# Two pairs of sequences in one scan, and a reordered first unit, in a delta-rule attention kernel with two expert layers

### What is the reference?

```python
k_n = k / (np.linalg.norm(k, axis=-1, keepdims=True) + 1e-06)
for t in range(S):
    kt, vt, bt = (k_n[:, :, t], v[:, :, t], beta[:, :, t, None])
    y[:, :, t] = np.einsum('bhd,bhde->bhe', q[:, :, t], state)
    v_old = np.einsum('bhde,bhd->bhe', state, kt)
    state = state + bt[:, :, :, None] * np.einsum('bhd,bhe->bhde', kt, vt - v_old)
```

### What does the change do?

Three things change; the sizes of the inputs and the number of units stay.

**The scan.** A unit now holds one chunk of each pair and, by turns, a second chunk of one pair (`step_of`). Its three chunks are scanned in two groups (`GR = 2`): group 0 is both pairs at once, 768 elements per partition in each handoff, group 1 is the one further chunk, 384 elements. The states of both pairs lie side by side in `st`. The reset at unit 4 is gone.

**The first unit.** The masks are made ahead of `norm` on DVE, and the copies of `sel` behind it. The root on ACT stands in front of the copies of the Gram products, and a bias of 1e-30 takes the place of the maximum on DVE. PE makes the key products of all three thirds first; the query products follow as `scores`. The first block of `warm` has 8 matmuls instead of 14, and `prepare(1)` begins with the first `write` instead of the second `apply`.

**Storage.** `hT` and `yv` of the expert loop lie in `tt` and `sig`.

```diff
+def step_of(q, j):
+    pair = (0, 1, q % 2)[j]
+    done = 3 * (q // 2) + (q % 2) * (2 if pair == 0 else 1)
+    return pair, done + (j == 2)
...
     def scan(q):
         steps = []
-        for j in range(JS):
-            s = q * JS + j
-            if s % (QS * JS):
-                steps.append(("read", s, j))
-            steps += [("apply", s, j), ("write", s, j)]
+        for i in range(GR):
+            s = q * GR + i
+            if s:
+                steps.append(("read", s, i))
+            steps += [("apply", s, i), ("write", s, i)]
         return steps
 
-    order += [("norm", 0, 0)] + [("gram", 0, i) for i in range(3)] + [event for event, _ in prepare(0)[0:5]]
-    order += [("router", 0, 0)] + [("gram", 1, i) for i in range(3)] + [("warm", 0, 14)]
+    order += [("norm", 0, 0)] + [("gram", 0, i) for i in range(3)] + [("scores", 0, i) for i in range(3)]
+    order += [event for event, _ in prepare(0)[0:5]]
+    order += [("router", 0, 0)] + [("gram", 1, i) for i in range(3)] + [("warm", 0, 8)]
...
     for step in scan(0):
-        if step[0:2] == ("apply", 1):
+        if step[0:2] == ("write", 0):
             later = prepare(1)
...
+    def places(i):
+        return range(0, PAIRS * SEQ) if i == 0 else range(PAIRS * SEQ, JU)
+    def width(i):
+        return W4 if i == 0 else WP
+    def state_of(q, i):
+        return slice(0, W4) if i == 0 else slice(q % 2 * WP, (q % 2 + 1) * WP)
...
-                nc.vector.tensor_tensor(z, z, ps_a[:, 0:2, 0:W4], ALU.subtract).then_inc(z_ready, 1)
+                nc.vector.tensor_tensor(z, z, ps_a[:, 0:2, 0:width(i)], ALU.subtract).then_inc(z_ready, 1)
...
-                nc.scalar.activation(ub[:], ps_a[:, 0:2, W4:2 * W4], ACT.Copy).then_inc(u_ready, 1)
+                nc.scalar.activation(ub[:, :, 0:width(i)], ps_a[:, 0:2, 0:width(i)], ACT.Copy).then_inc(u_ready, 1)
...
+        masks_of_rows()
+        masks_of_scores()
         for stage, q, i in order:
             att(stage, q, i)
             mlp(stage, q, i)
             if (stage, q) == ("norm", 0):
-                masks_of_rows()
-            elif (stage, q, i) == ("mask", 0, 0):
-                masks_of_scores()
+                units_of_y1()
...
             if stage == "gram":
+                if q == 0 and i == 0:
+                    act.wait_ge(squares_summed, 1)
+                    act.wait_ge(floor_ready, 1)
+                    nc.scalar.activation(length[:], sq[:], ACT.Sqrt, bias=floor[:, 0:1]).then_inc(root_ready, 1)
...
-                elif q == 0 and i == 0:
-                    act.wait_ge(squares_summed, 1)
-                    nc.scalar.activation(length[:], sq[:], ACT.Sqrt).then_inc(root_ready, 1)
...
+            elif stage == "scores":
+                pe.wait_ge(graw_copied, i + 1)
+                grams(q, i, 1).then_inc(scores_done, 1)
```

More of the change, by code:

```diff
@@ L791, in _ @@
                 nc.vector.scalar_tensor_tensor(
-                    out=yv[:], in0=ps_y[:, 0:DM], scalar=gate[:, 0:1], in1=mine_j[:, 0:DM],
+                    out=yv, in0=ps_y[:, 0:DM], scalar=gate[:, 0:1], in1=mine_j[:, 0:DM],
                     op0=ALU.mult, op1=ALU.add)\
@@ L919, in scan_free, with grams @@
                 pe.wait_ge(pt_ready, min(3 * q + 6, 3 * Q))
+        def grams(q, i, a):
+            banks = gram_banks(q, i)
+            for j in range(2):
+                for g in range(G2):
+                    for h in range(HH):
+                        n, to = ((G2 * j + g, h), (2 * G2 + HH * j + h, g))[a]
+                        for c in range(CG):
+                            part = slice(GP * c, GP * c + D)
+                            last = nc.tensor.matmul(
+                                banks[rows(to), c, n * C:(n + 1) * C], kq[part, q % 2, 2 * i + j, g, h, 0, :],
+                                kq[part, q % 2, 2 * i + j, g, h, a, :], start=True, stop=True)
+            return last
         def att(stage, q, i):
@@ L970, in att @@
             elif stage == "read":
-                s, b = q, q // JS % 2
+                s, unit, b = q, q // GR, q // GR % 2
                 if i == 0:
-                    scan_free(s // JS)
-                pe.wait_ge(st_ready, reads(s))
+                    scan_free(unit)
+                pe.wait_ge(st_ready, writes(s - 1))
+                first = state_of(unit, i).start
                 for a in range(2):
@@ L977, in att @@
                         pe.wait_ge(y_copied, s)
-                    for x in range(SEQ):
+                    for x, place in enumerate(places(i)):
                         for g in range(G2):
@@ L982, in att @@
                                     part, o = slice(GP * c, GP * c + D), x * W2 + g * D
-                                    last = nc.tensor.matmul(
-                                        ps_a[rows(h), 2 * a + c, o:o + D], kq[part, b, SEQ * i + x, g, h, a, :],
-                                        st[part, g, x * W2 + h * D:x * W2 + (h + 1) * D], start=True, stop=True)
+                                    state = st[part, g, first + x * W2 + h * D:first + x * W2 + (h + 1) * D]
+                                    last = nc.tensor.matmul(ps_a[rows(h), 2 * a + c, o:o + D], kq[part, b, place, g, h, a, :],
+                                                            state, start=True, stop=True)
                     last.then_inc((ks_done, q_done)[a], 1)
             elif stage == "apply":
-                s, b = q, q // JS % 2
-                if s % SB:
+                s, unit, b = q, q // GR, q // GR % 2
+                if s:
                     pe.wait_ge(z_ready, reads(s))
                 else:
-                    scan_free(s // JS)
-                for x in range(SEQ):
+                    scan_free(unit)
+                for x, place in enumerate(places(i)):
                     for c in range(CG):
                         for g in range(G2):
-                            n, o = CN * c + G2 * (SEQ * i + x) + g, W4 + x * W2 + c * D
+                            n, o = CN * c + G2 * place + g, x * W2 + c * D
                             for h in range(HH):
@@ L1016, in att @@
                     last.then_inc(s_done, 1)
[L1017 removed]
+                if s == 0:
                     pe.wait_ge(pt_ready, 3)
[L1019 removed]
+                else:
                     pe.wait_ge(q_copied, reads(s))
[L1021 to L1023 removed]
+                for x, place in enumerate(places(i)):
                     for h in range(HH):
                         for c in range(CG):
[L1026 removed]
+                            n, o = CN * c + HH * place + h, x * W2 + c * D
                             for g in range(G2):
@@ L1208 @@
     rows = run_bass_kernel_spmd(nc, [arrays], core_ids=[0]).results[0]["out"]
-    return np.ascontiguousarray(rows.reshape(b // SEQ, nk * JS, SEQ, C, h * d).transpose(0, 2, 1, 3, 4)).reshape(b * s, h * d)
+    result = np.empty((b // SEQ, SEQ, s // C, C, h * d), np.float32)
+    result[pairs, :, chunks] = rows.reshape(nq, JS, SEQ, C, h * d)
+    return result.reshape(b * s, h * d)
```

153 lines of the change are left out of this document (73 added, 80 removed).

### What does the profiler show before the change?

How to read it: one execution, slowest core, us unless ns; L and a number is a source line. 1 busy time by engine, 2 the same in 40 slices (tenths; PEclk the granted TensorE clock), 3 DMA queues, 4 the chain that set the end, 5 groups by cost and what they waited for, 6 DMA issues and landing times.

```text
span 966.6 us, 23070 instructions
## 1 busy us (share of the span) xinstructions
PE 938.2 (97%) x10087; PEld 627.2 (65%) x10087; DVE 450.6 (47%) x1100; ACT 163.6 (17%) x346; POOL 104.8 (11%) x136
## 2 busy tenths in 40 slices
PE   4999999999999999999999999999999999999995
PEld 4965656666666566666666665666555688778874
DVE  7967753767567557536753773212012211112121
ACT  3121211120121121122112211211111121111110
POOL 2010100011010110101010001001001222222221
PEclk9999999999999999999999999999999999999998
DMA  8820004003100400050032000000900125551400
GB/s 352 327 107 11 27 19 148 26 3 107 59 27 2 173 19 1 18 173 2 2 110 82 1 2 34 19 1 24 389 30 2 59 59 203 205 187 44 151 26 28
DMA packets 30299, 78.75 MB, mean 81 GB/s; under 512 B 4072, under 2 KB 20120, under 8 KB 29312
## 3 DMA queue, kind: packets, MB, share of 16 engines
q1 hardware_dynamic: 20112, 61.46, 17.5%
q10 hardware_dynamic: 6912, 9.55, 2.7%
q0 software_dynamic: 3184, 6.39, 2.2%
HBM read 65.34 MB, written 13.00 MB: 81 GB/s over the span
## 4 chain that ended last, share of the span: by engine, by line
PE 94%; DMA 2%; DVE 2%; POOL 1%; issue 0%; SPq 0%; ACT 0%; ACTq 0%; DVEq 0%; POOLq 0%
PE ps L1098 20%; PE ps L1074 19%; PE ps L1085 19%; PE ps L1152 9%; PE ps L1164 9%; PE ps L941 3%; PE ps L983 2%; PE ps L1039 2%; DMA prod<-in_turned_moe_w_out 1%; PE ps L998 1%; PE ps L1013 1%; PE ps L955 1%; PE ps L967 1%; PE ps L1028 1%; PE ps L1045 1%; PE ps L1137 1%
## 5 line engine op out<-in xcount | busy, mean ns | idle before, releaser
L1074 PE MATMUL ps<-xT,shared 128*128 128x384 f32 x576 | 204.9, 492 | 0.7 <-ACT xT L860 0.7
L1085 PE MATMUL ps<-xT,shared 128*128 128x384 f32 x576 | 204.7, 492 | 0.0
L1098 PE MATMUL ps<-wo,prod 128*128 128x393 f32 x576 | 201.7, 500 | 0.0
L693 DVE TENSOR_TENSOR prod<-sig,ps 128x384 f32<-128x384 f32 x96 | 52.8, 553 | 226.8 <-PE ps L1085 226.2
L1098 PEld LDWEIGHTS ps<-wo,prod 128*128 128x128 f32 x576 | 106.1, 190 | 72.6 <-issue 0.6
L1074 PEld LDWEIGHTS ps<-xT,shared 128*128 128x128 f32 x576 | 106.7, 190 | 70.2 <-issue 0.8
L1085 PEld LDWEIGHTS ps<-xT,shared 128*128 128x128 f32 x576 | 106.9, 190 | 69.8
L1152 PEld LDWEIGHTS ps<-xgT,arena 128*128 128x128 f32 x816 | 93.7, 192 | 5.1 <-ACT xgT L888 0.8
L1152 PE MATMUL ps<-xgT,arena 128*128 128x128 f32 x816 | 94.0, 275 | 0.6 <-ACT xgT L888 0.6
L865 ACT ACTIVATE sig<-ps 128x384 f32<-128x384 f32 x96 | 47.2, 491 | 272.1 <-PE ps L1074 272.1
L1164 PE MATMUL ps<-arena,hT 128*128 128x384 f32 x272 | 90.5, 486 | 0.0
(11 more groups left out here) (171 smaller groups left out, 706.4 us busy)
## 6 DMA issues: line engine op xcount, KB each, us to landing
arena<-in_moe_w SPq DMA_DIRECT2D x16, 1536.0 KB, 10.9
arena<-in_kq SPq DMA_DIRECT2D x7, 1536.0 KB, 9.0
x_scratch<-x ACTq DMA_DIRECT2D x24, 196.5 KB, 4.0
arena<-in_kn SPq DMA_DIRECT2D x8, 576.0 KB, 4.8
shared<-in_v SPq DMA_DIRECT2D x8, 576.0 KB, 10.2
arena<-in_kr SPq DMA_DIRECT2D x8, 576.0 KB, 4.7
out<-x ACTq DMA_DIRECT2D x24, 192.0 KB, 3.2
prod<-in_turned_moe_w_out SPq DMA_DIRECT2D x1, 2304.0 KB, 13.5
```

The costliest lines, as they stand in the source:

```text
L693: nc.vector.tensor_tensor(prod[:, f, :], sig[:, f % 2, :], ps_m[3 - f % 2][:, 0:CT], ALU.mult)\
L1074: last = nc.tensor.matmul(ps_m[f % 2][:, 0:CT], wg[:, a, f * P:(f + 1) * P], xT[:, a, :], start=(a == 0), stop=(a == KT - 1))
L1085: last = nc.tensor.matmul(ps_m[3 - f % 2][:, 0:CT], wv[:, a, f * P:(f + 1) * P], xT[:, a, :], start=(a == 0), stop=(a == KT - 1))
L1098: last = nc.tensor.matmul(ps_m[t][:, 0:XW], prod[:, a, t * P:(t + 1) * P], wo[:, a, :], start=(a == 0), stop=(a == NF - 1))
```

### What were the times without the change?

| | us |
|---|---|
| median of 3 runs | 966.62 |
| lowest, highest | 966.49, 969.09 |
| the profiled execution, its own time | 969.86 |
| its span, first to last instruction | 966.6 |
| PE busy | 938.2 (97%) |
| DVE busy | 450.6 (47%) |
| ACT busy | 163.6 (17%) |
| POOL busy | 104.8 (11%) |

### What happened to the run time?

Run time went down by 1.3%.

| | before | after |
|---|---|---|
| median, us | 966.56 | 955.12 |
| lowest to highest | 966.14 to 969.09 | 954.34 to 956.79 |
| profiled execution, its own time | 969.86 | 954.34 |
| its span | 966.6 | 952.5 |
| PE busy | 938.2 | 925.1 |

The ratio of the runs is 0.9873, with a 95% interval of 0.9849 to 0.9897. By the medians the change makes the kernel 11.4 us faster, by the interval of the ratio 10.0 to 14.6 us. The forecast was 955.1, so it was met more closely than the measurement can tell. The spans of the two profiled executions differ by 14.1 us, though, 2.7 more than the medians. So the sum that hit the median has to be checked against the trace part by part.

The account below looks back on a forecast made before the run. Handoff chains were taken to bound a head of some 68 us, PE's own time the next 620 us. Gains 2.5 + 1.8 + 6.3 + 1.4 - 0.5 = 11.5 us off the 966.62 median gave 955.1 us, range 952.5 to 959.0.

Parts of the forecast that it names:

- 19 visits fewer: Dense part, units 1 to 7: 61 scan visits between pieces become 42, each 0.33 us beside its matmuls; gain 6.3 us.
- The wait on `ub`: Unit 1: PE's wait where `apply` and `write` stood back to back goes with a piece between; gain 1.4 us.
- The extra state update: Dense part: one fewer `write` leaves out the state update, so 16 matmuls more; loss 0.5 us.
- The covers: Dense part: pieces hide the wide handoffs on DVE and ACT; put at zero, with up to 1 us against.
- The sum of 7.2: Dense part: total gain in us from fewer visits and the removed wait, less the extra state update.
- Scan of unit 0: Head: the wide chunk hides under the root, with 1.5 us cover; 5.82 us behind it become 4.02; gain 1.8 us.
- Fillers and first unit: Head: 12 filler records fewer on PE's path gain 2.5 us; DVE's reorder adds nothing, as DVE is ahead.
- If the DVE part did nothing, 43.0 would do too: Head: even without the reorder, DVE's transpose done at 43.0 would precede `off` near 44.4; no cost.
- The clock rival: Shortened head: TensorE's clock opens later or closes; some 3 us plus up to 2 us, 957 to 960; chance 0.10.
- Visits that cost nothing: Dense part: visits have no cost of their own, leaving only head, wait and extra update, 961.4 us; chance 0.05.
- Wide handoffs: Units 1 to 3: wide handoffs become waits; 0.2 us each in 7 units returns 4 us, 959; chance 0.12.
- a new entry for that copy in PE's list of waits: PE's waits: a new entry on the wide `ub` copy would show the prediction wrong; no size given.

Follow-up runs that it names:

- e5: Changed kernel with one gated piece put between state update and output in 13 write stages, so 13 more visits; 961.62 us, ratio 0.9944.
- e7: Kernel before with at least one whole piece behind every scan stage; 967.26 us, ratio 0.9990.
- e6: Kernel before with only the first unit's changes and 8 filler matmuls, scan as it was; 965.14 us, ratio 0.9976.
- e4: Changed kernel with the first unit's old order and 14 filler matmuls, so the paired scan alone; 958.29 us.
- e3: Changed kernel with the first unit's old order, 8 filler matmuls kept; 961.19 us.
- e2: Changed kernel with 14 instead of 8 matmuls in the first filler block; 958.80 us.
- e8: Changed kernel with 1 instead of 8 matmuls in the first filler block; 959.08 us, ratio 0.9904.
- e11: Changed kernel rerun without edit, on the chip of two later versions with added fillers; 956.68 us, ratio 0.9892.
- e1: Changed kernel rerun without edit; 957.43 us, ratio 0.9883.

### Why was the prediction right?

**Dense part: right.** 19 visits fewer at 0.33: e5 measured 0.34 for a visit put back, in both of its terms. The wait on `ub`, 1.4: e7 removed it alone and got 1.05 net of one visit. The extra state update, 0.5, was not measured by itself; a narrow output behind a state update takes 0.50 in the traces, which fits. The covers held: no wait on DVE or ACT in the dense part of any of the changed kernel's three profiles. The sum of 7.2 is what the traces show.

**Scan of unit 0: the right gain, without the cover.** 1.8 us, from 5.83 (e6) to 4.03 (after), with the root as late in both. But the prediction let the wide output copy end 1.5 us before the root, 5.4 us after `tt` was ready. It ended 6.97 us after it (47.01 to 53.98), level with the root; 1.1 us of the difference are two pauses of PE, which nothing in the trace of before showed.

**Fillers and first unit: the right size, the wrong reason, in part.** The prediction put 2.5 us down to 12 filler records and nothing to the reordering, since DVE was 3.9 us early. With the clock up at 36.9 to 38.5 us, as in all profiles of paired scans here, PE reaches `off` at 41.6 to 42.3 with 8 fillers and at 44.2 or 44.5 with 14, and the old order on DVE holds `off` until 43.1 and `tt` until 48.3. There, fillers alone bring 0.2 (e4 to e3), the reordering alone 0 (e4 to e2), both 2.3. The failed step is the sentence that DVE's part "alone is worth nothing, as long as PE is later", with the condition read off a single execution. "If the DVE part did nothing, 43.0 would do too" falls with it, since e3 lost 2.1 us by just that. For an execution in which the clock comes up at 43 us, like the profiled one of before, the step may hold; no profile of the changed kernel shows one. The estimate of 1.6 us for the reorder on DVE was 2.1 (first mask product at 11.40 instead of 13.48).

**Head against median.** The two profiled executions differ by 14.1 us in span, as before's one had its clock up late and after's early. The medians moved by 11.4. The filler term of 2.5 was derived for the late case, and the early case gives 2.3 for another reason, so that the sum of 11.5 fits both. That is luck in one term, not insight, and so is the agreement with the median to a few hundredths, when the medians of the changed kernel's three series lie 2.3 us apart.

Was the clock up late in before by chance, or does the change itself bring it up earlier? The late opening was profiled twice, in before and in e7, and the early one in the eleven others, e6 with its old scan among them. e4 has the old first unit with the paired scan and is early too, so an early one comes with either part of the change alone. The plain kernel before has no profile with an early clock, but its other executions allow an estimate. e6 without its loss of 1.6 us ahead of the experts would have a span of 961.4, which one of its other executions has; with the 2.1 to 2.3 us of the first unit that is 963.5 to 963.7. Seven of the 45 reruns of before have just that span, 3 us below the profiled 966.6. So before seems to have early openings as well, and against these 963.6 the changed kernel's 952.5 is 11.1 us less. How often either kernel is late stays open.

**The rivals.** The clock rival came true only when fillers were cut to one (e8). Visits that cost nothing are out (e5). Wide handoffs did not turn into waits in the dense part. In unit 0 one did: PE waits 0.3 us for the wide copy to `ub`, behind a single filler. The prediction named a new entry for that copy in PE's list of waits as a sign that it is wrong. The sign came; it costs little in unit 0 and says nothing of units 1 to 7, which it was meant for. The waits of 0.2, 0.8 and 1.3 us on the subtraction in unit 0 (after, e11, e5) are on the narrow one, which stands behind the root. One reading of the earlier trace rows was wrong as well: the last slice is at 5 too, not only the first; it lies behind the dense part, where nothing changed.

### What carries over to other kernels?

Where a small-tile stage interrupts a stream of full matmuls, count the visits, not only the matmuls: here each cost 0.34 us beside its work, so two steps fused into a wide one gain even when the amount of work is the same. Before calling an engine's slack free, ask at which clock the other engine's chain was profiled; two parallel chains must be shortened together, and each experiment that undoes one alone will show nearly the whole gain lost. Fillers that hold TensorE's clock can be too few as well as too many: here 14 cost 2.6 us and one cost 3.4 us at the first gated piece, against 8; the numbers between were not run.

### What did the runs show of the hardware?

**Pauses of PE without a wait.** In the wide groups PE stops for 0.2 to 1.4 us with nothing to wait for. In the changed kernel's first profile it is twice, in unit 0: after 61 of 64 records of `apply` and after 58 of 64 of the output product. PE's list of waits of the changed kernel, with the wait for the wide `ub` copy:

```profile
PE ps L1063 <- issue: 0.5, 1, 0.5
PE ps L1035 <- issue: 0.5, 1, 0.5
PE ps L1050 <- ACT ub L871: 0.3, 1, 0.3
```

All ten profiles with the paired scan have such entries; the three with the old scan (before, e6, e7) have none. In the dense part there is one in e5 (1.4 us) and one in e11 (1.1 us), both in unit 5 after 121 of the 128 records of the wide `read`. It makes the dense part of e11 689.9 us long, where after, e2, e3 and e4 have 688.5 or 688.6. So the wide groups have a cost, in some executions, that the prediction did not have. No run here tests its cause.

**The clock.** The record of the higher level begins at 36.8 to 38.5 us in eleven profiles and at 42.5 and 42.6 us in two (e7 and before). Falls to 0.50 come in otherwise equal executions after short idle times at `x_turn` (1.7 us lost in e1) and before the experts (1.6 us lost in e2, e3, e4 and e6).
